# Attention, gated MLP and mixture of experts on one core: unit 2's queries in a buffer of their own, the prelude of ScalarE and TensorE in another order, weights and keys laid out in one piece per partition

## The chip, the cores and the metric

The kernel runs on one core of a Trainium2 chip, in float32. The metric is the device time of one launch in microseconds (us). A profile of one execution was taken as well; its times are counted from the start of its span. TensorE multiplies matrices, VectorE, ScalarE and GpSimd (POOL in the profile) do elementwise work, SyncE (SP) issues nearly all DMAs in one queue, in program order, and 16 DMA engines carry them.

## The reference

```python
def sm_attn(qq, kk, vv):                     # softmax(scale * qq kk^T) vv
    ...
q_d = q.reshape(B, H, Sd, factor, D).mean(axis=3)      # k_d, v_d likewise; factor = 4
out_up = np.repeat(sm_attn(q_d, k_d, v_d), factor, axis=2)
mask = np.abs(pos[:, None] - pos[None, :]) < factor
out_local = ...                              # softmax over the masked scores, times v
attn_out = out_up + out_local                # q, k, v: 2 x 8 x 576 x 64
...
h = x @ w_in                                 # x: 1152 x 512, w_in: 512 x 2048
r = np.maximum(h, 0.0)
g = s * (r * r) + b
x = g @ w_out                                # 2048 x 512
...
for e in range(4):                           # p: normalised domain_probs
    h = np.maximum(x @ w1[e], 0.0)           # 512 x 1024
    out += p[:, e:e + 1] * (h @ w2[e])       # 1024 x 512
```

## The kernel before

The 1152 tokens are six attention units of 192 tokens, three per batch. Of each unit the kernel computes local scores (`scores`, `maxima`, `exps`, `normalise`, `turn`, `copy_turned`, `values`) and the pooled ones (the same names with `pooled_`). `copy_up` brings the pooled result to SBUF, and `sum_up` on VectorE adds the two into x, in blocks of 96 tokens. x is then split into a high part, which ScalarE writes (`x_high`), and a low part, which VectorE gets by subtraction (L894). Every float32 matrix product of the MLP and of the experts is made of three passes, high by high, high by low and low by high. So weights are split too: ScalarE writes `w_hi` (`split_high`, L696) and GpSimd, or VectorE in part of the first tile, `w_lo` (`split_low`, L1053 and L900).

Units 0 and 1 are done ahead of the MLP, in what is called the prelude here, with buffers of their own for each. Unit 2's scores too stand in the prelude, its rest and units 3 to 5 are done between MLP steps by the table `UNIT_AT`. The MLP has four tiles of 288 tokens, each with 16 steps n: an up product (`up_product`, L560), then the down product (`mlp_down`, L581) of two steps before. Its first product is the one with n=0. The experts follow, in tiles of 384 tokens (L560 and L605).

The order on each engine is written out by hand. All engines run their own program and meet at semaphores (`wait_ge`). SyncE's queue loads, in this order, keys and queries of units 0 and 1, pooled values (`v_raw`), values (`v_buf`, `v_buf1`), the first halves of weight chunks 0 and 1 (`load_half`), the columns `s_col` and `b_col`, unit 2's queries, the second halves, chunks 2 and 3, unit 2's values, and further chunks. A weight chunk is 1 MB, 128 partitions by 8 KB; eight slots hold them. Unit 2's queries go to `q_in`, the buffer that unit 0 has used, and `load_queries(2)` waits for unit 0's readers.

The lines that matter: L414 issues `b_col`, L363 the queries (`load_q`), L401 and L403 the keys of batch 0. L706 is `spread_queries`, which copies queries to `q_buf` on ScalarE, two activations a unit; L1031 and L1036 pool them on GpSimd. L731 is `copy_pooled_turned`, L738 `copy_up`, L743 `x_high`. On TensorE L510 is `turn`, L516 `pooled_turn`, L540 `values`, L528 `pooled_values`, L484 `scores`, L501 `pooled_scores`. L955 pools half of batch 0's keys on VectorE, L1016 to L1020 the rest on GpSimd, and its pooled values.

Of the kernel before, what the change touches and what calls it, by code (L numbers as in the profile page):

```python
# [131 lines left out]
def build(nc, q_d, k_d, vwin_d, vpool_d, ident_d, mask_d, win_d, wout_d, s_d, b_d, probs_d, w1_d, w2_d, out_d):  # L132
    ctx = ExitStack()
    with ctx:
        def semaphore(name):
# [173 lines left out]
        def chunk_source(c):  # L309
            if c < MLP_CHUNKS:  # L310
                j = c // 2
                if c % 2 == 0:
                    return win_d.rearrange("(k p) n -> p k n", p=P)[:, :, CHUNK_COLS * j:CHUNK_COLS * (j + 1)]
                return wout_d.rearrange("(f p) n -> p f n", p=P)[:, CHUNK_BLOCKS * j:CHUNK_BLOCKS * (j + 1), :]
# [1 line left out]
            if r < EXPERT_CHUNKS // 2:
                return w1_d[e].rearrange("(k p) n -> p k n", p=P)[:, :, CHUNK_COLS * r:CHUNK_COLS * (r + 1)]
            r -= EXPERT_CHUNKS // 2
            return w2_d[e].rearrange("(f p) n -> p f n", p=P)[:, CHUNK_BLOCKS * r:CHUNK_BLOCKS * (r + 1), :]

        def block_of(slot_tensor, c, fb):
            is_in = c % 2 == 0 if c < MLP_CHUNKS else (c - MLP_CHUNKS) % EXPERT_CHUNKS < EXPERT_CHUNKS // 2
            return slot_tensor[:, :, P * fb:P * (fb + 1)] if is_in else slot_tensor[:, fb, :]
# [37 lines left out]
        def sync_program(e):  # L361
# [27 lines left out]
            def load_keys(unit):  # L389
# [3 lines left out]
                e.dma_start(k_buf[:, :, :], k_d[1, :, :, UNIT * third:UNIT * third + UNIT + 2 * REACH]).then_inc(ld_kbuf, 16)  # L393
# [747 lines left out]
```

## Time and profile before

| what | value |
|---|---|
| median of 3 runs | 677.88 us (677.17 to 681.37) |
| time of the profiled execution | 677.93 us |
| its span | 676.0 us |
| TensorE busy | 648.6 us, 96% of the span |
| VectorE, ScalarE, GpSimd busy | 208.1, 195.2, 147.9 us |
| moved by DMA | 39.34 MB |

The span goes from the first to the last instruction; 1.9 us of the execution lie outside it. Busy time of different engines overlaps.

### The profile page before, as it was taken

To read this page: it belongs to the slowest core of one execution; us is meant where nothing else is said; L and a number is where in the kernel's file an instruction comes from. 1 tells how busy PE (TensorE), PEld (TensorE's weight loads), DVE (VectorE), ACT (ScalarE), POOL (GpSimd) and SP (SyncE) were. 2 spreads that over 40 slices of the span, in tenths; PEclk is the share of its full clock that TensorE was granted. 3 is DMA by queue.
4 is the path that set the end of the run, shared out by engine and by line. 5 is a ranking of instruction groups with operands and counts; after the bars stand their busy time and mean duration, and the time that the engine had idled before them with its cause. 6 is when DMAs were issued, how large, how long until landed. Compare 5 with 4: busy or idle time off the path is not lost.

```text
span 676.0 us, 11298 instructions
## 1 busy us (share of the span) xinstructions
PE 648.6 (96%) x4930; PEld 604.0 (89%) x4930; DVE 208.1 (31%) x406; ACT 195.2 (29%) x420; POOL 147.9 (22%) x130
## 2 busy tenths in 40 slices
PE   3489999999999999999999999999999999999998
PEld 2479999999999999999999999999999999999996
DVE  6375735435443333212121212121111212121212
ACT  3366644434432344322221122221122221111110
POOL 5477830010000045233330033320033320000000
PEclk9799999999999999999999999999999999999999
DMA  8991200200000255100013200013100000001011
GB/s 240 325 336 51 62 25 26 75 14 16 2 1 1 72 180 186 64 0 1 1 62 125 63 0 1 1 62 125 63 0 1 1 0 1 1 2 46 8 40 48
DMA packets 20021, 39.34 MB, mean 58 GB/s; under 512 B 1500, under 2 KB 5212, under 8 KB 19556
## 3 DMA queue, kind: packets, MB, share of 16 engines
q1 hardware_dynamic: 19684, 38.52, 17.4%
q8 instruction: 39, 0.64, 0.4%
q10 hardware_dynamic: 288, 0.10, 0.1%
q14 instruction: 10, 0.08, 0.0%
HBM read 36.26 MB, written 2.36 MB: 57 GB/s over the span
## 4 chain that ended last, share of the span: by engine, by line
PE 92%; SPq 2%; DVE 2%; ACT 2%; DMA 1%; issue 1%; ACTq 0%; DVEq 0%
PE banks L560 44%; PE banks L605 30%; PE banks L581 14%; DMA q_in<-q_dram 1%; SPq L414 1%; PE banks L528 1%; PE banks L540 1%; PE banks L516 1%; PE banks L510 1%; ACT q_buf L706 0%; PE banks L484 0%; PE banks L501 0%; ACT g_hi L796 0%; ACT x L743 0%; DVE banks L919 0%
## 5 line engine op out<-in xcount | busy, mean ns | idle before, releaser
L560 PE MATMUL banks<-x,w_hi 128*128 128x384 f32 (+1 forms) x1280 | 303.4, 323 | 2.8 <-DVE g_lo L921 1.7
L560 PEld LDWEIGHTS banks<-x,w_hi 128*128 128x128 f32 x1280 | 223.1, 188 | 12.7 <-ACT w_hi L696 2.3
L560 PE MATMUL banks<-x,w_lo 128*128 128x384 f32 (+1 forms) x640 | 206.0, 322 | 0.2 <-issue 0.2
L1053 POOL TENSOR_TENSOR w_lo<-w_raw,w_hi 128x512 fp32r<-128x512 f32 x86 | 111.6, 1304 | 339.3 <-ACT w_hi L696 339.3
L1003 DVE SCALAR_TENSOR_TENSOR g_lo<-banks,g_hi 128x384 fp32r<-128x384 f32 x96 | 53.6, 558 | 324.4 <-ACT g_hi L818 324.4
L818 ACT ACTIVATE g_hi<-banks 128x384 fp32r<-128x384 f32 x96 | 47.0, 490 | 326.9 <-PE banks L560 323.0
L560 PEld LDWEIGHTS banks<-x,w_lo 128*128 128x128 f32 x640 | 120.2, 188 | 0.0
L605 PE MATMUL banks<-w_lo,g_hi 128*128 128x512 f32 x288 | 114.0, 396 | 0.0
L605 PE MATMUL banks<-w_hi,g_hi 128*128 128x512 f32 x288 | 113.7, 395 | 0.0
L605 PE MATMUL banks<-w_hi,g_lo 128*128 128x512 f32 x288 | 111.8, 388 | 0.0
L581 PE MATMUL banks<-g_lo,w_hi 128*128 128x288 f32 x256 | 76.4, 298 | 0.0
L581 PE MATMUL banks<-g_hi,w_lo 128*128 128x288 f32 x256 | 75.8, 296 | 0.0
L581 PE MATMUL banks<-g_hi,w_hi 128*128 128x288 f32 x256 | 75.6, 295 | 0.0
L605 PEld LDWEIGHTS banks<-w_hi,g_lo 128*128 128x128 f32 x288 | 54.1, 188 | 12.9
L605 PEld LDWEIGHTS banks<-w_hi,g_hi 128*128 128x128 f32 x288 | 54.0, 187 | 9.1
L605 PEld LDWEIGHTS banks<-w_lo,g_hi 128*128 128x128 f32 x288 | 54.0, 187 | 7.6
L696 ACT ACTIVATE w_hi<-w_raw 128x512 fp32r<-128x512 f32 x96 | 57.7, 623 | 0.0
L919 DVE SCALAR_TENSOR_TENSOR banks<-g_full,s_col,banks 128x288 f32<-128x288 f32 x64 | 33.3, 520 | 70.3 <-ACT g_full L792 69.6
L581 PEld LDWEIGHTS banks<-g_lo,w_hi 128*128 128x128 f32 x256 | 48.2, 188 | 0.0
L581 PEld LDWEIGHTS banks<-g_hi,w_lo 128*128 128x128 f32 x256 | 48.2, 188 | 0.0
L581 PEld LDWEIGHTS banks<-g_hi,w_hi 128*128 128x128 f32 x256 | 48.1, 188 | 0.0
L796 ACT ACTIVATE g_hi<-banks,b_col 128x288 fp32r<-128x288 f32 x64 | 32.1, 501 | 45.9 <-DVE banks L919 45.9
(70 smaller groups left out, 311.2 us busy)
## 6 DMA issues: line engine op xcount, KB each, us to landing
w_raw<-w_dram SPq DMA_DIRECT2D x16, 1024.0 KB
w_raw<-w_in_dram SPq DMA_DIRECT2D x3, 1024.0 KB
w_raw<-w_out_dram SPq DMA_DIRECT2D x3, 1024.0 KB
v_buf<-vwin_dram SPq DMA_DIRECT2D x12, 216.0 KB
q_in<-q_dram SPq DMA_DIRECT2D x6, 384.0 KB, 6.1
v_raw<-vpool_dram SPq DMA_DIRECT2D x4, 576.0 KB
out_dram<-acc SPq DMA_DIRECT2D x9, 256.0 KB, 2.4
k_buf<-k_dram SPq DMA_DIRECT2D x3, 396.0 KB, 4.3
```

The costliest lines, as they stand in the source:

```text
L414: e.dma_start(b_col[:, :], b_d).then_inc(ld_sb, 16)
L510: mm = e.transpose(turned_view(unit)[:, b, w, :], a_loc[:, at:at + P], ident[:, :])
L516: mm = e.transpose(pooled_turned_view(unit)[:, c, w, :], work_of(unit)["a_pool"][:, w, PKEYS * c:PKEYS * (c + 1)], ident[:, :])
L560: mm = e.matmul(h, a[:, k, cols], m, start=(k == 0 and j == 0), stop=(k == KB - 1 and j == 2))
L581: mm = e.matmul(banks[:, d, 0:width], a[:, fb, cols], m[:, 0:width], start=(f == 0 and j == 0), stop=(f == F_BLOCKS - 1 and j == 2))
L605: mm = e.matmul(banks[:, bank, :], a[:, rows], w[:, fb, :], start=(f == 0 and j == 0), stop=(f == E_BLOCKS - 1 and j == 2))
L696: e.activation(block_of(w_hi[i], c, fb), block_of(w_raw[i], c, fb), ACT.Copy).then_inc(w_hi_done, 1)
L796: e.activation(g_hi[bufs][i][:, 0:width], h, ACT.Identity, bias=b_col[:, :]).then_inc(g_hi_done, 1)
L818: e.activation(g_hi[bufs][i][:, :], banks[:, 4 + n % 2, 0:TILE], ACT.Relu).then_inc(relued, 1)
L919: e.scalar_tensor_tensor(h, full, s_col[:, :], h, ALU.mult, ALU.mult).then_inc(squared, 1)
L1003: e.scalar_tensor_tensor(g_lo[bufs][i][:, :], banks[:, 4 + n % 2, 0:TILE], 0.0, g_hi[bufs][i][:, :].bitcast(F32), ALU.max, ALU.subtract).t ...
L1053: e.tensor_tensor(block_of(w_lo[i], c, fb), block_of(w_raw[i], c, fb), block_of(w_hi[i], c, fb).bitcast(F32), ALU.subtract).then_inc(w_lo_ ...
```

## The change

Unit 2's queries get a buffer of their own, `q_in2`, in the memory of x block 2, and a semaphore `ld_q2`. Their load is issued right behind that of unit 1's, with no wait. `sum_up(1)`, which writes x blocks 2 and 3, waits for the readers of `q_in1` and `q_in2` instead. On ScalarE `spread_queries(2)` moves up behind `exps(0)`, `copy_up(0)` down behind unit 1's copies, and `copy_up(1)` up ahead of the first weight splits. On TensorE `pooled_values(0)` moves behind unit 1's turns. The columns are issued by ScalarE's queue. The keys, stored per unit with their borders, and the weights, stored per chunk, lie in DRAM so that a load reads one piece per partition (keys of two or three units at once: one piece per unit); for w_in and w1 the order within the chunk in SBUF changes with it. VectorE pools its half of batch 0's keys in three reductions.

```diff
@@ sync
-            e.dma_start(k_all[0][:, :, 0:first_cols], k_d[0][:, :, 0:first_cols]).then_inc(ld_k0_first, 16)
+            e.dma_start(k_all[0][:, 0, :, :], k_d[0, 0]).then_inc(ld_k0_first, 16)
             load_q(0).then_inc(ld_q, 16)
-            e.dma_start(k_all[0][:, :, first_cols:], k_d[0][:, :, first_cols:]).then_inc(ld_k0_rest, 16)
+            e.dma_start(k_all[0][:, 1:, :, :], k_d[0, 1:].rearrange("u p h s -> p u h s")).then_inc(ld_k0_rest, 16)
             load_q(1).then_inc(ld_q1, 16)
+            load_q(2).then_inc(ld_q2, 16)
...
-            e.dma_start(s_col[:, :], s_d).then_inc(ld_sb, 16)
-            e.dma_start(b_col[:, :], b_d).then_inc(ld_sb, 16)
-            load_queries(2)
...
-                e.dma_start(pick(w_raw[i]), pick(chunk_source(c))).then_inc(ld_w[i], 16)
+                fbs = slice(2 * half, 2 * half + 2)
+                e.dma_start(w_raw[i][:, fbs, :], chunk_source(c)[:, fbs, :]).then_inc(ld_w[i] if half else ld_half[c], 32)
@@ tensor
-            pooled_values(0)
             turn(1)
             pooled_turn(1)
+            pooled_values(0)
@@ scalar
+            e.dma_start(s_col[:, :], s_d).then_inc(ld_sb, 16)
+            e.dma_start(b_col[:, :], b_d).then_inc(ld_sb, 16)
...
             exps(0)
+            spread_queries(2)
             pooled_exps(0)
...
-            copy_up(1)
             x_high(2)
@@ vector
             def sum_up(unit):
                 e.wait_ge(local_out, unit + 1)
                 e.wait_ge(up_copied, unit + 1)
-                if unit == 2:
+                if unit == 1:
+
+                    e.wait_ge(q_spread, 5)
+                    e.wait_ge(pooled_q, 4)
+                elif unit == 2:
...
+            for third in range(UNITS_PER_BATCH):
+                e.tensor_reduce(k_pool[:, own:, UNIT // FACTOR * third:UNIT // FACTOR * (third + 1)],
+                                k_all[0][:, third, own:, REACH:REACH + UNIT].rearrange("p h (s t) -> p h s t", t=FACTOR),
+                                AX.X, ALU.add).then_inc(pooled_k_dve, 1)
@@ host
+    blocks = CHUNK_BLOCKS
+    w_in = inputs["moe_w_in"].reshape(KB, P, F_BLOCKS // blocks, blocks, P).transpose(2, 1, 3, 0, 4)
+    w_out = inputs["moe_w_out"].reshape(F_BLOCKS // blocks, blocks, P, D_MODEL).transpose(0, 2, 1, 3)
```

On ScalarE, behind unit 1's first exponentials, the order of before is as follows. In the names 0 and 1 are the unit's buffers, or the chunk in `w_hi0` and `w_hi1`; `q_buf_95` serves units 0 and 2.

```order
L710 ACTIVATE banks<-banks 128x264
L717 ACTIVATE banks,sum_pool_0_108<-banks,stat_pool_0_107 128x144 x3
L710 ACTIVATE banks<-banks 128x264
L725 ACTIVATE at_0_103<-banks 128x768
L717 ACTIVATE banks,sum_pool_1_132<-banks,stat_pool_1_131 128x144 x3
L706 ACTIVATE q_buf_95<-q_in_94 64x48x16 x2
L731 ACTIVATE at_pool_0_104<-banks 72x768
L738 ACTIVATE up_0_105<-banks 128x192
L725 ACTIVATE at_1_127<-banks 128x768
L731 ACTIVATE at_pool_1_128<-banks 72x768
L743 ACTIVATE x_73<-x_full_74 128x384 x2
L696 ACTIVATE w_hi0_49<-w_raw0_65 128x4x128
```

The same stretch of ScalarE now:

```order
L706 ACTIVATE banks<-banks 128x264
L702 ACTIVATE q_buf_95<-q_in2_123 64x48x16 x2
L713 ACTIVATE banks,sum_pool_0_108<-banks,stat_pool_0_107 128x144 x3
L706 ACTIVATE banks<-banks 128x264
L721 ACTIVATE at_0_103<-banks 128x768
L713 ACTIVATE banks,sum_pool_1_133<-banks,stat_pool_1_132 128x144 x3
L727 ACTIVATE at_pool_0_104<-banks 72x768
L721 ACTIVATE at_1_128<-banks 128x768
L727 ACTIVATE at_pool_1_129<-banks 72x768
L734 ACTIVATE up_0_105<-banks 128x192
L739 ACTIVATE x_73<-x_full_74 128x384 x2
L734 ACTIVATE up_1_130<-banks 128x192
```

The two activations that spread unit 2's queries have moved ahead of both `pooled_exps`, `up_0` behind both units' transposed copies, and `up_1` ahead of the first split.

On TensorE, between unit 0's turns and unit 2's scores, before:

```order
L516 MATMUL banks<-ident_110,a_pool_0_102 72x128 x6
L540 MATMUL banks<-at_0_103,v_buf_97 64x48 x32
L528 MATMUL banks<-at_pool_0_104,v_pool_99 64x48 x16
L510 MATMUL banks<-ident_110,a_loc_1_125 128x128 x6
L516 MATMUL banks<-ident_110,a_pool_1_126 72x128 x6
L540 MATMUL banks<-at_1_127,v_buf1_123 64x48 x32
L528 MATMUL banks<-at_pool_1_128,v_pool_99 64x48 x16
```

and now:

```order
L507 MATMUL banks<-ident_110,a_pool_0_102 72x128 x6
L531 MATMUL banks<-at_0_103,v_buf_97 64x48 x32
L501 MATMUL banks<-ident_110,a_loc_1_126 128x128 x6
L507 MATMUL banks<-ident_110,a_pool_1_127 72x128 x6
L519 MATMUL banks<-at_pool_0_104,v_pool_99 64x48 x16
L531 MATMUL banks<-at_1_128,v_buf1_124 64x48 x32
L519 MATMUL banks<-at_pool_1_129,v_pool_99 64x48 x16
```

Unit 0's pooled values (`at_pool_0`) now stand behind unit 1's transposes.

On SyncE, the queue of loads from unit 1's queries on, before:

```order
L363 DMA q_in1_122<-q_dram 128x768
L405 DMA v_raw00_117<-vpool_dram 72x2048
L406 DMA v_raw01_118<-vpool_dram 72x2048
L366 DMA v_buf_97<-vwin_dram 54x1024 x2
L366 DMA v_buf1_123<-vwin_dram 54x1024 x2
L376 DMA w_raw0_65<-w_in_dram 128x4x256
L376 DMA w_raw1_66<-w_out_dram 128x2x512
L413 DMA s_col_90<-s_dram 128x1
L414 DMA b_col_91<-b_dram 128x1
L363 DMA q_in_94<-q_dram 128x768
L376 DMA w_raw0_65<-w_in_dram 128x4x256
L376 DMA w_raw1_66<-w_out_dram 128x2x512
```

and now:

```order
L357 DMA q_in1_122<-q_dram 128x768
L357 DMA q_in2_123<-q_dram 128x768
L399 DMA v_raw00_117<-vpool_dram 72x2048
L400 DMA v_raw01_118<-vpool_dram 72x2048
L360 DMA v_buf_97<-vwin_dram 54x1024 x2
L360 DMA v_buf1_124<-vwin_dram 54x1024 x2
L370 DMA w_raw0_65<-w_in_dram 128x1024
L370 DMA w_raw1_66<-w_out_dram 128x1024
L370 DMA w_raw0_65<-w_in_dram 128x1024
L370 DMA w_raw1_66<-w_out_dram 128x1024
```

The third load of queries has moved from behind the weight halves and columns to ahead of the pooled values, and the columns are gone from this queue.

## Rows read from the trace of the kernel before

**Rows 1.** The page: totals of TensorE; GB/s moved in 40 equal slices

```profile
PE 648.6 (96%) x4930; PEld 604.0 (89%) x4930; DVE 208.1 (31%) x406; ACT 195.2 (29%) x420; POOL 147.9 (22%) x130
...
GB/s 240 325 336 51 62 25 26 75 14 16 2 1 1 72 180 186 64 0 1 1 62 125 63 0 1 1 62 125 63 0 1 1 0 1 1 2 46 8 40 48
```

**Rows 2.** Table by stage: us, busy us, granted clock, DMA share, GB/s

```profile
0.00:39.80 39.80, 18.20 (x582) 15.10 (x582) 21.44 (x48) 16.00 (x34) 18.98 (x26) 0.87 0.94 285
...
100.00:676.00 576.00, 571.81 (x3837) 531.38 (x3835) 149.09 (x297) 143.90 (x310) 86.92 (x72) 1.00 0.11 38
```

**Rows 3.** Chain of waits, first 110 us: start, us, what

```profile
8.07 8.61 SPq L414
...
16.80 10.03 DMA q_in<-q_dram
...
28.58 0.81 ACT at_pool L731
```

**Rows 4.** TensorE in order of time: start, us, line [idle before, releaser]

```profile
16.84 0.94 PE L501 MATMUL banks<-k_pool,q_pool 128*32 128x144 f32 x23 [1.55 <-issue]
...
20.18 0.85 PE L516 MATMUL banks<-ident,a_pool 128*72 128x128 f32 x6 [1.59 <-DVE a_pool L873]
20.95 1.15 PE L540 MATMUL banks<-at,v_buf 54*64 54x48 f32 x64
29.44 1.95 PE L528 MATMUL banks<-at_pool,v_pool 72*64 72x48 f32 x32 [7.34 <-ACT at_pool L731]
...
35.65 1.14 PE L528 MATMUL banks<-at_pool,v_pool 72*64 72x48 f32 x32
...
39.80 0.50 PE L560 MATMUL banks<-x,w_hi 128*128 128x288 f32 x2 [1.09 <-DVE x L894]
...
44.15 0.50 PE L560 MATMUL banks<-x,w_hi 128*128 128x288 f32 x2 [0.58 <-DVE g_lo L921]
```

**Rows 5.** ScalarE in order of time

```profile
10.14 1.71 ACT L706 ACTIVATE q_buf<-q_in 64x768 f32<-64x768 f32 x2 [3.13 <-DMA q_in<-q_dram]
...
15.32 0.35 ACT L717 ACTIVATE banks<-banks,stat_pool 128x144 f32<-128x144 f32 x1 [3.20 <-DVE stat_pool L845]
...
26.85 1.71 ACT L706 ACTIVATE q_buf<-q_in 64x768 f32<-64x768 f32 x2 [6.34 <-DMA q_in<-q_dram]
...
35.85 1.13 ACT L696 ACTIVATE w_hi<-w_raw 128x512 fp32r<-128x512 f32 x2
...
37.96 1.05 ACT L743 ACTIVATE x<-x_full 128x384 fp32r<-128x384 f32 x2 [0.76 <-DVE x_full L890]
```

**Rows 6.** VectorE in order of time

```profile
22.13 0.61 DVE L873 TENSOR_TENSOR a_pool<-banks,sum_pool 128x432 f32<-128x432 f32 x1
...
35.57 1.03 DVE L894 TENSOR_TENSOR x<-x_full,x 128x384 fp32r<-128x384 f32 x2 [2.54 <-ACT x L743]
37.30 1.15 DVE L890 TENSOR_TENSOR x_full<-banks,up 128x192 f32<-128x192 f32 x4 [0.71 <-ACT up L738]
38.52 1.49 DVE L894 TENSOR_TENSOR x<-x_full,x 128x384 fp32r<-128x384 f32 x2
```

**Rows 7.** Table by short stages

```profile
7.50:10.00 2.50, 1.40 (x96) 1.28 (x96) 2.43 (x4) 0.00 (x0) 1.16 (x2) 1.00 0.98 337
...
25.00:27.50 2.50, 0.00 (x0) 0.00 (x0) 0.00 (x0) 0.65 (x1) 0.60 (x2) 0.50 1.07 365
...
45.00:47.50 2.50, 2.50 (x20) 2.33 (x18) 2.40 (x5) 1.18 (x3) 2.06 (x2) 1.00 1.04 409
```

**Rows 8.** GpSimd in order of time

```profile
8.76 0.82 POOL L1016 TENSOR_TENSOR k_pool<-k_all 128x288 f32<-128x288 f32 x1 [6.54 <-DMA k_all<-k_dram]
...
20.59 1.27 POOL L1020 TENSOR_TENSOR v_pool<-v_pool,v_raw 72x512 f32<-72x512 f32 x1
...
39.61 5.26 POOL L1053 TENSOR_TENSOR w_lo<-w_raw,w_hi 128x512 fp32r<-128x512 f32 x4 [0.48 <-ACT w_hi L696]
```

**Rows 9.** DMA issues: size, us from issue to landing

```profile
b_col<-b_dram SPq DMA_DIRECT2D x1, 0.5 KB, 18.1
```

More of the change, by code:

```diff
@@ L267, in loaded_q @@
         def loaded_q(unit):
-            return q_in1 if unit == 1 else q_in
+            return {1: q_in1, 2: q_in2}.get(unit, q_in)
         def v_of(unit):
@@ L310, in chunk_source @@
             if c < MLP_CHUNKS:
[L311 to L314, printed above, removed]
+                return (win_d if c % 2 == 0 else wout_d)[c // 2]
             e, r = divmod(c - MLP_CHUNKS, EXPERT_CHUNKS)
[L316 to L323, printed above, removed]
+            half = EXPERT_CHUNKS // 2
+            return w1_d[e, r] if r < half else w2_d[e, r - half]
         def x_blocks(part, k, blocks):
@@ L348, in q_loaded @@
         def q_loaded(unit):
-            return 16 * (1 + max(unit - 1, 0))
+            return 16 * (1 + max(unit - 2, 0))
         def v_loaded(unit):
@@ L392, in load_keys @@
                     e.wait_ge(scored, unit)
[L393 removed]
+                e.dma_start(k_buf[:, :, :], k_d[1, third]).then_inc(ld_kbuf, 16)
             def load_values(unit):
@@ L473, in scores @@
                 q, third = q_of(unit), unit % UNITS_PER_BATCH
-                k, k_off = (k_all[0], UNIT * third) if unit < UNITS_PER_BATCH else (k_buf, 0)
+                k = k_all[0][:, third] if unit < UNITS_PER_BATCH else k_buf
                 s, n = s_loc(unit), SUBS * WINS
@@ L693, in split_high @@
                 i = c % SLOTS
-                e.wait_ge(ld_w[i], 32 * (c // SLOTS) + (16 if c < 2 and fb < 2 else 32))
-                e.activation(block_of(w_hi[i], c, fb), block_of(w_raw[i], c, fb), ACT.Copy).then_inc(w_hi_done, 1)
+                if c < 2 and fb < 2:
+                    e.wait_ge(ld_half[c], 32)
+                else:
+                    e.wait_ge(ld_w[i], 32 * (c // SLOTS + 1))
+                e.activation(w_hi[i][:, fb, :], w_raw[i][:, fb, :], ACT.Copy).then_inc(w_hi_done, 1)
             def spread_queries(unit):
-                e.wait_ge(ld_q1, 16) if unit == 1 else e.wait_ge(ld_q, q_loaded(unit))
+                if unit in (1, 2):
+                    e.wait_ge(ld_q1 if unit == 1 else ld_q2, 16)
+                else:
+                    e.wait_ge(ld_q, q_loaded(unit))
                 if unit >= 2:
@@ L1023, in pool_queries @@
             def pool_queries(unit):
-                e.wait_ge(ld_q1, 16) if unit == 1 else e.wait_ge(ld_q, q_loaded(unit))
+                if unit in (1, 2):
+                    e.wait_ge(ld_q1 if unit == 1 else ld_q2, 16)
+                else:
+                    e.wait_ge(ld_q, q_loaded(unit))
                 if unit >= 2:
@@ L1041, in pool_keys @@
                 own = HP // 2 if b == 0 else HP
-                src = k_all[b][:, 0:own, REACH:REACH + SEQ].rearrange("p h (s t) -> p t h s", t=FACTOR)
-                sum_of_four([src[:, t] for t in range(FACTOR)], k_pool[:, 0:own, :], pooled_k)
+                src = k_all[b][:, :, 0:own, REACH:REACH + UNIT].rearrange("p u h (s t) -> p t u h s", t=FACTOR)
+                dst = k_pool[:, 0:own, :].rearrange("p h (u s) -> p u h s", u=UNITS_PER_BATCH)
+                sum_of_four([src[:, t] for t in range(FACTOR)], dst, pooled_k)
             def pool_values(b, kc):
```

49 lines of the change are left out of this document (25 added, 24 removed).

## The prediction

> **What bounds the kernel now.** I read the engine totals first: TensorE is busy 648.6 us of a 676.0 us span, so only its idle or slowed time is to be had [rows 1]. The table by stage says where: from 100 us on it is busy 571.8 of 576.0 us, before 39.80 only 18.2 of 39.8 [rows 2]. Edits that matter must act in these first 40 us, the prelude (attention units 0 and 1, first x blocks, first weight splits).
>
> Next the chain of waits there [rows 3]. It runs along SyncE's issues: that of `b_col` (L414) holds the queue for 8.61 us, so unit 2's queries are issued only at 16.80 and land 10.03 us later, at 26.85. ScalarE has `spread_queries(2)` (two activations, L706, 1.71 us) ahead of `copy_pooled_turned(0)` (L731), so that copy, whose input left TensorE at 21.03, starts at 28.58 [rows 3 to 5]. TensorE stands still 7.34 us before L528, which is written ahead of `turn(1)` and all of unit 1. Between 25 and 27.5 us its granted clock is 0.50, the lower level, after that idleness began at 22.10 [rows 4, 7]; L528 x32 takes 1.95 us at 29.44 but 1.14 at 35.65. The MLP's first product starts at 39.80 [rows 4].
>
> **The new chain, in the change's order.** Unit 2's queries now follow unit 1's, which had landed by 10.14; 384 KB more at 337 GB/s are 1.2 us, so they land near 11.3 [rows 5, 7]. ScalarE spreads them after `exps(0)` (about 0.4 us from 11.85), done by 14.0; its next work begins at 15.32, when the maxima are there [rows 5]. Hidden, with 1.3 us of cover, and nothing holds ScalarE after 20.5 any more.
>
> On TensorE, with durations at the full clock: `values(0)` ends at 22.10 as before; `turn(1)`, six transposes as L516's 0.85, to 22.95; `pooled_turn(1)` 0.85 to 23.8 (VectorE's a_pool for it ends at 22.74); `pooled_values(0)` 1.14, `values(1)` 1.15, `pooled_values(1)` 1.14, less some 0.1 at each seam, where rows overlap: 26.95 [rows 4, 6]. The copies that they need (0.81 us each) end at 21.9, 23.8 and 24.6, GpSimd's pooled values at 21.86, each ahead of use [rows 3, 8]. `copy_up(1)`, short, ends at 27.3. VectorE is through unit 0's x by 27.4 (copy_up(0) at 25.2, four adds 1.15, two subtractions 1.03) and through the first two adds of unit 1 at 28.0 [rows 6]. ScalarE has two weight splits (0.57 each) between `copy_up(1)` and `x_high(2)` now: 28.5, then 0.53 to 29.0 [rows 5]. The subtraction (L894) is 0.52 alone; the pair at 38.52 took 1.49, so a second one cost some 0.5 more there: 29.6 to 30.0. The first product stands at 29.7 to 30.2, against 39.80 [rows 4, 6]. **Term A: -9.8.**
>
> GpSimd comes nearly late instead. Its `w_lo` operations (L1053) take 1.3 us each (5.26 for four), and product n=2 needs the fifth. Before, that was the third of the four from 39.61, done near 43.6, just ahead of n=2 at 44.15 [rows 4, 8]. Now the first can start when ScalarE's first split ends, 27.9; five in a row end at 34.4, some 0.3 later if VectorE holds them up: about 34.65, against 44.15. **Term B: 0.3 of term A is given back, -9.5 in all.** Otherwise n=2 is set by VectorE's g_lo, whose chain begins behind the x subtractions and moves by term A.
>
> That pair of L894, 1.49 us beside GpSimd's splits and 1.03 without them, is the row on which the two engines are seen to hinder each other [rows 6, 8]. The Trainium skill (SBUF — State Buffer, SBUF: two separate sides) makes it an exclusive lock: a VectorE operation with two SBUF inputs and a GpSimd operation wait for each other's whole instruction. By that both subtractions stand in the row of five splits, which would end near 35.5, and the time would be 668.8.
>
> **One piece per partition.** Keys were read in pieces of 792 and 1536 bytes, weights in 2 KB (1 KB in the first halves of w_in); now 3168 bytes and 8 KB (4 KB for halves). From 7.5 to 10 us the engines moved 337 GB/s at a share of 0.98, in the stretch with batch 1's keys, 9312 bytes a piece, 409 GB/s [rows 7]. GpSimd waits for the keys until 8.76 [rows 8]; the 1.55 MB up to there are 4.6 us at 337 GB/s and 3.8 at 409. So the prelude starts 0 to 0.8 us earlier. VectorE's one pooling reduction of keys becomes three over the same elements, beside GpSimd's three adds: at most two more starts, hidden. I take the middle. **Term C: -0.4.** The Trainium skill (DMA: Bandwidth & Descriptors, Specifications) puts the smallest transfer for line rate at 512 bytes; by it no old piece was too small, term C is 0, and the time 668.4. For the weights I count no gain: they are not waited for.
>
> **What the queue must still deliver.** Ahead of `values(0)` now lie 1188 KB of keys, 1152 queries, 1152 v_raw, 432 v: 4.0 MB. The page's slices (16.9 us each) give 240, then 325 GB/s: 4.0 MB at 16.8 us on average over the DMA engines [rows 1]. A late engine is bounded by 20.95, when L540 started with no DMA wait, plus 1.2 for the queries [rows 4]. TensorE comes there at 20.7: a cost of 0 to 1.4, and I take 0. The values of unit 1 follow 0.4 MB later and are needed at 24.7. The first weight halves end at 5.5 MB, 21.5 us on average; `b_col`, queued behind them before, landed at 8.07 + 18.1 = 26.2, so at worst 27.4 with the queries [rows 1, 3, 9]. I take 24.5; needed at 27.3. The second halves come 2.9 us later (1 MB at 365 GB/s), needed near 29.5 [rows 7]. Then 512 KB are used per product pair of over 3 us, and arrive in half that. The two columns cost ScalarE two issues ahead of its waits for queries: hidden. The new wait ahead of VectorE's `sum_up(1)` is for the spread and the pooling of unit 2's queries, which lie in x blocks 2 and 3. GpSimd pools them right behind its 21.86, some 2.3 us; VectorE comes at 27.4: free unless GpSimd is 3 us late, and behind it would stand the x subtractions and `maxima(2)`. In the chip, weight operands of 4 x 128 become 512 in a row; both forms alternate already within L1053's 5.26 us for four: nothing.
>
> **Sum.** -9.5 - 0.4 = -9.9 us. The profiled run took 677.93, its span 676.0, and the median of the runs is 677.88, so the bases agree: **668.0 us**. About 1%, 6.8 us, is what a measurement of this kernel can tell from no change.
>
> **Rivals.**
> 1. *Weights late.* L414's 8.61 us no longer throttle SyncE, and the queries go ahead of the weights, while the engines move but 240 GB/s on average up to 16.9 us [rows 1, 3]. If the halves land 2 to 5 us after 27.3, ScalarE's split, GpSimd's five and the products follow one for one: 670 to 673. Against it stands the average above. Chance 0.14.
> 2. *The half clock stays.* If TensorE still gets 0.50 over part of the prelude, for 7 us of its chain there or for the first products, it loses up to 3.5 us: 670.5 to 672.5. For it: the prelude's mean clock is 0.87 and TensorE is busy less than half of it [rows 2]. Against: the clock fell in the idle stretch from 22.10, which the new order fills. Chance 0.10.
> 3. *More than forecast.* TensorE's gap of 1.55 us ("issue") inside unit 1's pooled scores [rows 4] closes as well: 664.5 to 666. Chance 0.09.
> 4. *Slower.* Without that stall the DMA engines that v_raw and v (72 and 54 partitions) leave out run ahead into whole chunks, and take bandwidth from those that carry everything. To lose the gain the halves must land at 37.2, 11 us after 26.2; from that point it is slower, 679 to 686. The 240 GB/s show that few engines can bind; a loss so large shows nowhere. Chance 0.03.
> 5. *The queries were not the wait*: something else holds L731, and the time stays near 677. In ScalarE's rows only its own queue stands before it [rows 5]. Chance 0.02.
>
> **How the numbers follow.** The forecast keeps 0.62 (666 to 670, with the ends of term C and of the v loads). The range, 665.0 to 673.0, takes in rivals 1 and 2 and most of 3. Faster by over 1% (below 671.1) is the forecast, rival 3 and under half of 1 and 2: 0.80; within 1% the rest of these and rival 5, 0.16; slower 0.04, rival 4 and a little for what I don't see.
>
> **What would show it.** Right: no DMA wait of ScalarE after 12 us; unit 0's L528 behind `pooled_turn(1)` near 23.8; clock 1.00 from 20 to 35 us; first product at 29 to 30.5, n=2 at 34 to 35; and behind the first product a stretch of 636.2 us as before (676.0 less 39.80). Wrong: ScalarE idle before its first weight split (rival 1), 0.50 in the windows (rival 2), a gap ahead of `values(0)`, or another length behind the first product, which I take as fixed.

## Result and profile after

The changed kernel took 674.09 us by median (672.02 to 675.98, 10 runs) beside 678.34 us for the kernel before (677.17 to 681.85, 10 runs). The ratio is 0.993, 95% interval 0.9914 to 0.9946: faster by 0.7%, within the 1% band, and above the forecast range of 665 to 673. The profiled execution took 672.67 us with a span of 670.6, against 677.93 and 676.0.

The prelude in the changed kernel. First TensorE in order of time; the columns are those of [rows 4]:

```profile
18.16 0.87 PE L501 MATMUL banks<-ident,a_loc 128*128 128x128 f32 x6 [0.94 <-DVE a_loc L862]
20.91 1.49 PE L507 MATMUL banks<-ident,a_pool 128*72 128x128 f32 x6 [1.88 <-DVE a_pool L871]
22.33 1.96 PE L531 MATMUL banks<-at,v_buf 54*64 54x48 f32 x64
24.23 1.54 PE L501 MATMUL banks<-ident,a_loc 128*128 128x128 f32 x6
25.56 1.49 PE L507 MATMUL banks<-ident,a_pool 128*72 128x128 f32 x6
26.97 1.40 PE L519 MATMUL banks<-at_pool,v_pool 72*64 72x48 f32 x32
28.30 1.15 PE L531 MATMUL banks<-at,v_buf 54*64 54x48 f32 x64
29.38 1.14 PE L519 MATMUL banks<-at_pool,v_pool 72*64 72x48 f32 x32
...
33.51 0.50 PE L550 MATMUL banks<-x,w_hi 128*128 128x288 f32 x2 [1.06 <-ACT w_hi L689]
...
38.93 0.50 PE L550 MATMUL banks<-x,w_hi 128*128 128x288 f32 x2 [1.03 <-DVE g_lo L923]
```

The stall of 7.34 us is gone, as is ScalarE's wait for unit 2's queries. But the five groups from L507 at 20.91 to L519 at 26.97 add up to 7.9 us where rows at the full clock give 4.9, and unit 0's `pooled_turn` (L507) starts at 20.91, later than its 20.18 of before [rows 4]. Product n=2 starts at 38.93 (44.15 before).

The table by short stages (us; busy us of TensorE, its weight load, VectorE, ScalarE, GpSimd; granted clock; DMA share; GB/s):

```profile
5.00:7.50 2.50, 0.80 (x38) 0.61 (x42) 2.21 (x7) 0.84 (x1) 0.00 (x0) 1.00 0.78 252
20.00:22.50 2.50, 1.59 (x14) 1.09 (x14) 2.33 (x8) 1.23 (x7) 2.42 (x2) 0.65 1.07 251
22.50:25.00 2.50, 2.50 (x68) 2.41 (x69) 0.89 (x3) 0.75 (x1) 2.26 (x5) 0.50 0.97 331
25.00:27.50 2.50, 2.50 (x20) 1.97 (x20) 0.00 (x0) 1.23 (x2) 0.00 (x0) 0.50 1.00 392
```

The clock falls to the lower level in spite of the new order, earlier than before (0.50 at 25 to 27.5 then [rows 7]), after TensorE's idle 1.88 us ahead of L507. GpSimd, ScalarE and VectorE of the same execution:

```profile
8.85 0.82 POOL L1019 TENSOR_TENSOR k_pool<-k_all 128x288 f32<-128x288 f32 x1 [6.62 <-DMA k_all<-k_dram]
```

```profile
11.91 1.71 ACT L702 ACTIVATE q_buf<-q_in 64x768 f32<-64x768 f32 x2
```

```profile
14.32 0.17 DVE L843 TENSOR_SCALAR stat_pool<-stat_pool 128x3 f32<-128x3 f32 x1
...
18.65 1.28 DVE L843 TENSOR_SCALAR stat_pool<-stat_pool 128x3 f32<-128x3 f32 x1
...
30.07 1.09 DVE L896 TENSOR_TENSOR x<-x_full,x 128x384 fp32r<-128x384 f32 x2
31.07 1.14 DVE L892 TENSOR_TENSOR x_full<-banks,up 128x192 f32<-128x192 f32 x4
32.38 2.42 DVE L896 TENSOR_TENSOR x<-x_full,x 128x384 fp32r<-128x384 f32 x2 [0.16 <-ACT x L739]
```

Keys are no earlier (8.76 before [rows 8]). L843 is an operation on 3 numbers a partition. It took 0.17 us at 14.32, where GpSimd was idle; beside GpSimd's sums of `v_raw` it took 1.28 and made `a_pool` late. The same operation of the kernel before had lost less there:

```profile
18.48 0.72 DVE L845 TENSOR_SCALAR stat_pool<-stat_pool 128x3 f32<-128x3 f32 x1
```

The subtraction of x (L896) took 2.42 us for the pair beside GpSimd's row of splits, 1.49 before [rows 6].

### The profile page after: what moved, and what is told of

It is laid out like the page before. It is cut to its first block, busy times and chain, and to the rows that moved or that the text cites. A ratio compares the mean times of both kernels' runs of the same rounds, so it can differ in the third digit from the quotient of the medians.

```text
span 670.6 us, 11300 instructions
## 1 busy us (share of the span) xinstructions
PE 649.7 (97%) x4930; PEld 604.6 (90%) x4930; DVE 209.4 (31%) x408; ACT 195.7 (29%) x420; POOL 148.3 (22%) x130
## 4 chain that ended last, share of the span: by engine, by line
PE 93%; DVE 3%; ACT 1%; DMA 1%; issue 1%; POOL 0%; SPq 0%; ACTq 0%; DVEq 0%; POOLq 0%
PE banks L550 45%; PE banks L595 30%; PE banks L571 14%; DMA k_all<-k_dram 1%; PE banks L531 1%; PE banks L519 1%; PE banks L507 1%; PE banks L475 1%; PE banks L492 1%; PE banks L501 1%; DVE x L896 0%; ACT g_hi L794 0%; ACT x L739 0%; DVE banks L921 0%; ACT q_buf L702 0%
## 5 line engine op out<-in xcount | busy, mean ns | idle before, releaser
L921 DVE SCALAR_TENSOR_TENSOR banks<-g_full,s_col,banks 128x288 f32<-128x288 f32 x64 | 33.3, 520 | 69.9 <-ACT g_full L790 69.3
```

Source lines behind the costliest of these rows:

```text
L921: e.scalar_tensor_tensor(h, full, s_col[:, :], h, ALU.mult, ALU.mult).then_inc(squared, 1)
```

## The experiments

Eighteen more measurements were made, three of them repeats, in batches on one chip each, with the kernel before (678 to 679 us by median) in every batch. All but `layout_only` and `order_only` start from the changed kernel.

**Batch 1.** `again` is the changed kernel once more.

> The changed kernel once more, as the base for the others on the same chip, with a second profile. Its 10 runs spread from 672.0 to 676.0 us where 0.3% was usual, so a second trace may show what varies. All theories: median 673 to 675 us, first MLP product near 33.5 us. If the half clock is what varies, a run with a mean granted clock of 1.000 should be the fastest; if something else does, not.

Measured: 673.21 us (672.9 to 674.67), ratio 0.9907 (0.9878 to 0.9936), span 670.8. The granted clock alone doesn't sort the runs: of the ten of the changed kernel, the two with a mean clock of 1.000 took 675.6 and 674.62 us, the fastest, 672.02, had 0.995. The repeat's trace is read below, where the second batch's keys are discussed.

`cols_on_sync`:

```diff
@@ scalar
-            e.dma_start(s_col[:, :], s_d).then_inc(ld_sb, 16)
-            e.dma_start(b_col[:, :], b_d).then_inc(ld_sb, 16)
@@ sync, behind load_chunk(3)
+            e.dma_start(s_col[:, :], s_d).then_inc(ld_sb, 16)
+            e.dma_start(b_col[:, :], b_d).then_inc(ld_sb, 16)
```

> The two columns of 128 pieces of 4 bytes go from ScalarE's queue to SyncE's, behind weight chunk 3. Theory 'columns': on a second queue beside the keys they held the DMA engines up (252 GB/s from 5 to 7.5 us, where before had 327), so without them batch 0's keys land about 0.8 us earlier, GpSimd starts at 8.0 instead of 8.85 us, and the kernel gains 0.5 to 0.8 us. Rival 'pieces': the rate there is the pieces' or the engines' own, the keys still land at 8.7 and the time is the same.

Measured: 673.11 us, ratio 0.99 (0.9867 to 0.9933). GpSimd's first row and the window 5 to 7.5 us:

```profile
7.48 0.83 POOL L1019 TENSOR_TENSOR k_pool<-k_all 128x288 f32<-128x288 f32 x1 [5.26 <-DMA k_all<-k_dram]
```

```profile
5.00:7.50 2.50, 0.79 (x38) 0.61 (x42) 2.21 (x7) 0.84 (x1) 0.02 (x1) 1.00 1.03 417
```

The keys come 1.4 us earlier, more than the 0.8 expected, and the time does not follow: TensorE then stands still without a releaser, "issue", for 2.30 us at 16.40 and 3.55 at 32.18.

`filled`: 18 transposes of TensorE behind `scores(0)` and 10 behind `turn(0)`, whose results nobody reads.

```diff
@@ tensor, behind scores(0); the same with 10 behind turn(0)
+            for _ in range(18):
+                e.transpose(banks[:, 6, 384:512], ident[:, :], ident[:, :])
```

> TensorE gets 18 more transposes of the identity, whose result nobody reads, behind the local scores of unit 0 (it sits idle 3.4 us there), and 10 more behind turn(0) (idle 1.9 us). Theory 'clock': the half clock from about 21 to 27.5 us costs the chain 2.9 us (L507, L531, L501, L507 and L519 took 7.9 us where full-clock rows give 4.9); filled, the clock stays at 1.00, the first product comes at 30.5 to 31.5 us instead of 33.5, and the kernel gains 2 to 3 us. Rival 'order': the chain waits on VectorE and ScalarE, so the first product moves by less than 1 us even at the full clock.

Measured: 675.61 us (672.93 to 676.74), ratio 0.9935 (0.9906 to 0.9965). The clock was 1.00 from 2.5 to 35 us, and the durations were those of my forecast. All the same nothing was gained, beside 673.21 us of `again`:

```profile
22.06 1.15 PE L531 MATMUL banks<-at,v_buf 54*64 54x48 f32 x64 [1.40 <-DMA v_buf<-vwin_dram]
...
30.80 0.56 PE L519 MATMUL banks<-at_pool,v_pool 72*64 72x48 f32 x12 [2.01 <-issue]
...
37.00 0.70 PE L492 MATMUL banks<-k_pool,q_pool 128*32 128x144 f32 x6 [3.77 <-issue]
```

`values(0)` waited 1.40 us for its load, then came pauses of 1.04, 2.01 and 3.77 us. Behind the last the clock fell (0.50 from 37.5 us on).

`splits_behind`: ScalarE's first two `split_high` behind `x_high(3)`, so that GpSimd's row starts later.

```diff
@@ scalar
-            split_high((0, 0))
-            split_high((1, 0))
             x_high(2)
             x_high(3)
+            split_high((0, 0))
+            split_high((1, 0))
```

> ScalarE makes the first two weight splits behind x_high(3) instead of ahead of x_high(2), as the kernel before did in part, so that GpSimd's splits start 1 us later. Theory 'lock': VectorE's pair of x subtractions took 2.42 us because GpSimd ran beside it, 1.09 without; here it takes 1.1 to 1.5 and ends near 32.8 instead of 34.8 us; but GpSimd's fifth split then ends near 38.5, so the n=2 product comes at 38 to 38.6 instead of 38.9: a gain of 0.3 to 0.9 us. Rival 'start': the pair is slow by itself, nothing is gained and GpSimd's later start costs up to 1 us.

Measured: 673.67 us, ratio 0.9911 (0.9878 to 0.9944). VectorE and GpSimd:

```profile
34.01 1.09 DVE L896 TENSOR_TENSOR x<-x_full,x 128x384 fp32r<-128x384 f32 x2
```

```profile
35.16 7.46 POOL L1060 TENSOR_TENSOR w_lo<-w_raw,w_hi 128x512 fp32r<-128x512 f32 x6 [6.62 <-ACT w_hi L689]
```

The pair takes 1.09 instead of 2.42, so GpSimd's row was its cost. The first product waits longer for its weights (it comes 4.3 us behind the last pooled values, 3.0 in the changed kernel), but `squared_relu` of n=2 on VectorE (L921) comes 13.6 us behind them instead of 14.2: about half of the 1.3 us is kept. It doesn't show in the time of this profile, in which `values(0)` waited for its load longer than anywhere else, and the second batch's keys came late (see below):

```profile
24.89 1.96 PE L531 MATMUL banks<-at,v_buf 54*64 54x48 f32 x64 [3.37 <-DMA v_buf<-vwin_dram]
```

**Batch 2.** `layout_only` is the kernel before with the one-piece layout of keys and weights alone; `order_only` is the changed kernel with the old layout (old pieces, one pooling reduction of keys). Between them they hold the whole diff.

> The kernel before with the one-piece layout alone: queries of unit 2, orders and columns as before. Theory 'columns': with no columns on a second queue the keys land near 7.5 us instead of 8.6, so GpSimd starts at 7.5 instead of 8.76, and the chain up to pooled_turn(0) (L516 at 20.18) moves 0.5 to 1.2 us forward. The wait for the queries stays, but SyncE's stall at b_col shrinks with the number of pieces (the 8.61 us), so they may land at 20 to 24 us instead of 26.85: 672 to 676 us. Rival 'pieces do nothing': keys at 8.6, queries at 26 to 27, 677 to 679 us.

Measured: 677.13 us (675.14 to 678.18, 10 runs), ratio 0.997 (0.9948 to 0.9991).

> The changed kernel with keys and weights laid out as before in DRAM and on the chip; buffer, orders and the columns' queue as changed. If the layout does nothing, this is the changed kernel: 673 to 674.5 us. If the small pieces matter, keys land later than 8.7 us, the first weight halves later than 26.3, and the time is 675 to 677.

Measured: 675.8 us (673.75 to 679.39, 10 runs), ratio 0.9973 (0.9954 to 0.9992). The two ratios multiply to 0.994, near the 0.993 of both. GpSimd's first row in each, layout first:

```profile
7.47 0.84 POOL L1007 TENSOR_TENSOR k_pool<-k_all 128x288 f32<-128x288 f32 x1 [5.24 <-DMA k_all<-k_dram]
```

```profile
9.79 0.82 POOL L1027 TENSOR_TENSOR k_pool<-k_all 128x288 f32<-128x288 f32 x1 [7.56 <-DMA k_all<-k_dram]
```

So the layout alone brings the keys 1.3 us earlier (8.76 before), and the columns on ScalarE's queue take that away again.

`filled_few`: instead of 28 transposes, nine wide products of 396 columns as filler (six behind `scores(0)`, three behind `turn(0)`), fewer instructions for the same cover.

```diff
@@ tensor
+            for _ in range(6):
+                e.matmul(banks[:, 7, 0:396].rearrange("p (h s) -> p h s", h=2), ident[:, :], k_all[0][:, 0, 0:2, :], start=True, stop=True, skip_group_check=True)
```

> As filled, but the idle stretches are filled with 9 wide products of 396 columns in place of 28 transposes, so TensorE has 18 more rows of work instead of 56. The run with 28 kept the clock at 1.00 until 35 us and still gained nothing: TensorE stood 2.0 and 3.8 us in gaps that nothing released, each ending 1.3 to 1.6 us after a 16 KB packet of the instruction queue. Theory 'instructions': those gaps take the clock's place; with fewer added instructions they shrink, the first product comes at 31 to 33 us, and the kernel is 670.5 to 673 us. Rival 'clock alone': the clock stays at 1.00, there are no gaps, 670 to 671. Rival 'neither': 673 to 675.

Measured: 674.19 us, ratio 0.9943 (0.9921 to 0.9965), with pauses of 2.74 us at 30.71 and 1.74 at 36.71.

`chunks_held`:

```diff
@@ sync
+            load_values(2)
             load_chunk(2)
             load_chunk(3)
-            load_values(2)
```

> SyncE loads unit 2's values ahead of chunks 2 and 3, so its wait for local_out holds these 2 MB back until about 22 us. Theory 'instructions behind bulk loads': with the engines less loaded until then, v_raw and v land earlier (GpSimd's first v_raw sum at 14.0 instead of 14.7 to 15.6, L531 at 20 instead of 21.2 to 22.3), and TensorE's gap near 29 us stays below 0.5 us: first product at 31 to 32.5 us, 671 to 672.5 us. Rival 'few engines': v_raw and v are bound by the 12 and 9 engines that carry them whatever the others do, nothing moves before 22 us, chunks 2 and 3 come later and the time is 673 to 675.

Measured: 672.49 us, ratio 0.9913 (0.9897 to 0.993).

**Batch 3, the second batch's keys.** `keys_first` and `keys_behind` move one load on SyncE's queue, the latter behind `load_queries(3)` and `load_keys(3)`:

```diff
@@ sync, keys_first
-            e.wait_ge(x_summed, 2 * WINS)
-            load_chunk(7)
             e.wait_ge(scored, 3)
             e.wait_ge(pooled_k, 1)
             e.wait_ge(pooled_k_dve, UNITS_PER_BATCH)
             e.dma_start(k_all[1][:, :, :, :], k_d[1].rearrange("u p h s -> p u h s")).then_inc(ld_k1, 16)
+            e.wait_ge(x_summed, 2 * WINS)
+            load_chunk(7)
```

> The changed kernel with the second batch's keys issued ahead of MLP chunk 7 on SyncE's queue, nothing else. In the earlier repeat of the changed kernel the prelude ended 1.9 us earlier than in the profile of the changed kernel, and yet the spans are 670.8 and 670.6: GpSimd waited 2.34 us for the second batch's keys, which came at 52.43, so its part of the weight splits fell beside VectorE's x subtraction at 57.10 (2.73 us for the pair, 1.09 without), and TensorE waited 1.81 us at 63.21. Theory 'floor': the first 50 us of DMA set when these keys land, so no gain of the prelude beyond some 5.4 us can be kept. With the keys one chunk (1 MB, some 2.6 us) earlier, GpSimd's first addition of them shows no DMA wait or a short one, the wait at 63 us is gone, and the span is 668.0 to 669.5 where the prelude is as fast as in the repeat, 670.5 where it is as slow as in the first profile: median 671 to 673, 1 to 2 us under the unchanged changed kernel. Rival 'prelude alone': what is lost is lost ahead of 40 us, the later wait is noise: median 673 to 674, and the DMA wait on the keys moves to chunk 7.

> The changed kernel with the second batch's keys issued one step later, behind unit 3's queries and keys (780 KB, some 2.0 us at the rates of these traces). It doubles the suspected cost. Theory 'floor': GpSimd's first addition of these keys starts near 54.4, its splits fall beside VectorE's subtraction in every run, TensorE waits 2 to 4 us between 58 and 66 us, and the span is 672.5 to 674.5: median 675 to 677. Rival 'prelude alone': within 0.5 us of the changed kernel, 673 to 674.

Measured: 672.5 us (ratio 0.9911, 0.9883 to 0.9939) and 675.24 us (0.995, 0.9931 to 0.997): 2.7 us apart on the same chip, with intervals that just overlap. GpSimd and VectorE in `keys_behind`, then VectorE in `keys_first`:

```profile
55.67 1.50 POOL L1019 TENSOR_TENSOR k_pool<-k_all 128x576 f32<-128x576 f32 x1 [2.56 <-DMA k_all<-k_dram]
```

```profile
60.36 2.73 DVE L896 TENSOR_TENSOR x<-x_full,x 128x384 fp32r<-128x384 f32 x2
63.01 1.78 DVE L902 TENSOR_TENSOR w_lo<-w_raw,w_hi 128x512 fp32r<-128x512 f32 x1
```

```profile
57.95 1.09 DVE L896 TENSOR_TENSOR x<-x_full,x 128x384 fp32r<-128x384 f32 x2
```

`keys_first_chunks_held` has both edits, `keys_first_held_cols` those and the columns of `cols_on_sync`.

> The second batch's keys ahead of chunk 7 and unit 2's values (which wait on TensorE) ahead of chunks 2 and 3: the kernel with held chunks reached 672.49, and showed the same wait, 0.69 us at 63.03 behind keys that GpSimd waited 1.11 us for. Theory 'floor': both gains add up, span 668 to 669.5, median 670.5 to 672. Rival: nothing beyond the kernel with held chunks, 672 to 673.

> The kernel before this one in the list, with the two column vectors on SyncE's queue behind chunk 3 as well: first batch's keys 1.4 us earlier at GpSimd (7.48 against 8.9 in the earlier trace), so unit 0's chain starts earlier. If instruction supply is what takes the place of every wait removed in the prelude, TensorE shows an idle stretch that nothing released, of 1 to 3.5 us, between 15 and 40 us, and the median is that of the kernel before it in the list within 1 us (671 to 672.5). If the keys are worth what they come earlier, 669 to 670.5.

Measured: 671.67 us (0.9904, 0.9878 to 0.993) and 672.85 us (0.9919, 0.9891 to 0.9946). In the second the earlier keys are once more paid with pauses, of 2.69 us at 16.98 and 3.81 at 33.62.

**Batch 4, bulk loads held.** `bulk_held` is `keys_first_chunks_held` with one wait; `bulk_held_short` waits for `local_out` 2 instead; `best_again` is `keys_first_chunks_held` unchanged.

```diff
@@ sync
             load_values(2)
+            e.wait_ge(scored, 3)
             load_chunk(2)
```

> The best kernel so far (second batch's keys ahead of chunk 7, unit 2's values ahead of chunk 2), and MLP chunks 2 and later issued only when unit 2's scores are done, near 31 us, so that no bulk load runs from about 28 to 33 us. Theory 'bulk loads delay the instructions': the 16 KB instruction packet comes earlier, and TensorE's pause inside unit 2's score products, 2.83 us in the kernel without the hold, is under 1 us; the first MLP product comes 2 us earlier. What the hold costs behind that depends on chunk 2, needed near 39 us. Median 669 to 671.5 if chunks and keys still come in time, up to 674 if the keys come late. Theory 'instruction supply is late by itself': the pause stays at 2.5 to 3 us with the DMA engines idle around it; the median is that of the kernel without the hold or up to 3 us more.

> The same with a shorter hold: chunks 2 and later wait for unit 1's local value products, near 26.4 us, so the DMA engines run dry for 1 us or less near 27.5 to 28.5. Theory 'bulk loads delay the instructions': pause of 1 to 2.5 us, median 670.5 to 672. Theory 'late by itself': pause 2.5 to 3 us, median 671 to 673.

> Second batch's keys ahead of chunk 7 and unit 2's values ahead of chunks 2 and 3, unchanged, for comparison on this chip: 671 to 673 by median, pause of 0.3 to 1 us if TensorE's clock has fallen to half between 20 and 27 us, 2.8 us if it has not.

Measured: 672.53, 671.97 and 672.54 us, ratios 0.9917, 0.9896 and 0.9907, all within each other's intervals. Both holds lost the pause of 2.83 us that `keys_first_chunks_held` had in batch 3 (none, and 0.26 us), but each had slack ahead of it: clock 0.58 from 20 to 22.5 us in the first; in the second, before the hold began, a pause of its own, the longest of all:

```profile
21.61 1.67 PE L493 MATMUL banks<-k_pool,q_pool 128*32 128x144 f32 x23 [5.18 <-issue]
```

And `best_again`, without a hold, had no pause either, at a clock of 0.52, 0.50 and 0.62 from 20 to 27.5 us. By median the hold alone gained nothing. That left the cause open, and batch 5 was made for it.

**Batch 5, filler with and without the hold.** `few_and_hold` is `bulk_held` with the nine wide products of `filled_few`; `few_no_hold` is the same without the wait on `scored`; the third repeats the first.

> The keys first, unit 2's values ahead of chunk 2, chunks 2 and later held until unit 2's scores are done, and nine wide products of TensorE as filler (their results are not used), which keep its clock full. Theory 'bulk loads delay the instructions': TensorE's pause near 28 to 31 us, 2.74 us in the kernel with the filler alone, is under 1 us at a granted clock of 1.00. Theory 'late by itself': the pause is 2.3 to 3.5 us, though the DMA engines move less than 300 GB/s around it.

> The same without the hold of chunks 2 and later. Both theories: a pause of 2.3 to 3.5 us near 28 to 31 us, as in the kernel with the filler alone.

> The kernel with filler and hold once more, because a single profile can be helped by a slack of chance ahead of the pause: the same as for its first run.

Measured: 670.95 us (670.65 to 671.25, 2 runs; ratio 0.9867, 0.9813 to 0.9921), 674.99 us (674.68 to 676.35, 4 runs; 0.9951, 0.9931 to 0.9972) and 671.51 us (671.42 to 671.61, 2 runs; 0.9876, 0.9823 to 0.9929). TensorE in the kernel without the hold, then with it:

```profile
31.45 0.45 PE L519 MATMUL banks<-at_pool,v_pool 72*64 72x48 f32 x2 [2.49 <-issue]
...
37.61 0.54 PE L550 MATMUL banks<-x,w_hi 128*128 128x288 f32 x2 [2.08 <-issue]
```

```profile
32.56 0.50 PE L551 MATMUL banks<-x,w_hi 128*128 128x288 f32 x2 [1.11 <-ACT w_hi L695]
35.10 0.50 PE L551 MATMUL banks<-x,w_hi 128*128 128x288 f32 x2 [0.71 <-POOL w_lo L1066]
37.95 0.51 PE L551 MATMUL banks<-x,w_hi 128*128 128x288 f32 x2 [1.03 <-DVE g_lo L929]
```

and the stage from 27.5 to 30 us of each, in the same order:

```profile
27.50:30.00 2.50, 1.46 (x58) 1.28 (x50) 2.04 (x6) 1.05 (x2) 0.00 (x0) 1.00 1.09 315
```

```profile
27.50:30.00 2.50, 2.48 (x115) 2.13 (x108) 2.25 (x7) 1.49 (x4) 0.00 (x0) 1.00 0.60 185
```

With the hold no row of TensorE's between 9 and 66 us has an "issue" wait, at a clock of 1.00 from 20 to 35 us, and the first product of the MLP comes at 32.56 with 8.1 us of filler work still in TensorE's rows. The spans are 669.4 and 669.3 us, against 672.5. By median this is the fastest version that ran. Its lead over the others (ratios 0.9867 and 0.9876 against 0.9896 and more, on few runs and another chip) isn't settled: the profile of `bulk_held`, the same hold without filler, has a shorter span, 668.4 us, among runs from 670.41 to 674.9. The lead over the kernel without the hold, 3.5 to 4 us on the same chip, is settled.

## Why the prediction was wrong

The forecast for the profiled execution was 668.0 us, its time 672.67: 4.7 us too much, and all of it stands at n=2, which I had at 34.65 less 0.4 and which started at 38.93. Behind it the span had 631.7 us left, before 631.9: that the rest is fixed held in this execution. The step that cost most is "with durations at the full clock", 2.8 of the 4.7 us. By the steps:

- **Term A, the stall goes: right in its mechanism, mis-sized.** Spread hidden at 11.91 (forecast behind 11.85), no DMA wait of ScalarE after it, unit 0's L519 behind `pooled_turn(1)`: as forecast. But first product at 33.51 instead of 29.7 to 30.2, so the term was -6.3, not -9.8. Of that miss, 0.6 us is unit 0's chain, late through VectorE beside GpSimd (L843, 1.28 where before had 0.72), which I had put "at 22.10 as before". 2.8 us is the step "with durations at the full clock": the clock fell, which was rival 2, to which I gave 0.10. From the last value products to the first MLP product both forecast and trace have 3.0 us.
- **Term B, n=2 behind GpSimd's fifth split: wrong.** The limit was VectorE. The pair of L896 beside the splits took 2.42 where I took 1.49 from the row of before, and from there to `g_lo` it is 4.0 us as before: 0.7 of the miss. The Trainium skill (SBUF — State Buffer, SBUF: two separate sides), the rule of the exclusive lock, had both engines in one row; the trace agrees with the lock (2.42 and 1.09 with and without GpSimd), but the delay that counted fell on VectorE: the fifth split ended about 6.8 us after the first began (an estimate, from 8.11 for six), as I had it.
- **Term C, -0.4 for longer pieces: wrong, +0.1.** Not because pieces don't matter: `layout_only` brought the keys to 7.47. The step that failed is "the two columns cost ScalarE two issues: hidden". Two loads of 128 pieces of 4 bytes on a second queue, beside the keys, brought the rate from 5 to 7.5 us to 252 GB/s where SyncE's queue alone has 417, and the keys to 8.85. That is 1.4 us. The Trainium skill (DMA: Bandwidth & Descriptors, Specifications) wants at least 512 bytes for line rate; by it the old pieces of 792 bytes were long enough. The trace of `layout_only` differs (423 GB/s from 5 to 7.5 us, 327 before), and the measurement decides. The pieces of 4 bytes are far below that figure.

These five parts (0.5 at the keys, 0.6 in unit 0's chain, 2.8 by the clock, 0 up to the first product, 0.7 at L896) are 4.6 of 4.7 us. The remaining 1.4 us up to the median of 674.09 is that the profiled execution was one of the faster ones. What made the others slower wasn't profiled; loads are one candidate, as GpSimd's first sum of `v_raw` started at 14.73 us here and at 18.40 in `splits_behind`, which has the same order of loads.

**The half clock alone doesn't explain the time.** `filled` takes it away up to 35 us and gains nothing. The experiments show three limits behind it that my sum didn't have or put at 0.

*Unit 0's values come late.* I had bounded their load ("a cost of 0 to 1.4, and I take 0"). In the changed kernel's profile `values(0)` didn't wait, because TensorE itself came late, at 22.33. In ten of the seventeen other profiles that have the new order it waited 0.27 to 3.37 us for `v_buf` (1.07 in `again`, 1.40 in `filled`, 2.11 in `keys_first`). So this term isn't 0 once the chain ahead of it is on time.

*TensorE's instructions come late.* In the kernels whose clock was full from 22.5 to 27.5 us and whose bulk loads weren't held, TensorE stood still for 2.0 to 3.8 us inside unit 2's score products or just ahead of them (`order_only`, `filled`, `filled_few`, `few_no_hold` and all four of batch 3). In `chunks_held` and `again`, with 0.50 from 22.5 to 25 us, it was 0.36 and 0.98; in `splits_behind`, with 0.50 from 25 to 27.5, 0.63; in the changed kernel and in `best_again`, slowed up to 27.5, nothing. `cols_on_sync` doesn't fit the order: 0.69 from 22.5 to 25 us and yet 3.55. The trace's list of DMA packets has packets of 16 KB on the instruction queue, and each such pause ends 1.2 to 1.7 us behind the end of one (in `few_no_hold` packets from 28.95 to 30.15 and from 35.05 to 36.14, work again at 31.45 and 37.61). With the hold the same packets start at 26.85 and 30.56, and in the repeat at 26.57 and 30.02, and the pauses are gone. In all three profiles with this hold the later of the two starts at 29.9 to 30.6, in the fourteen of the new order without a hold at 33.5 to 38.9. Shown, then: bulk loads delay the packets, and the delay cost 3 to 4 us in this prelude once it ran at the full clock. Bulk loads aren't all that sets them: in the changed kernel the earlier of the two started at 25.98, at a DMA share of 1.00, which helps to explain why it shows no pause. Behind a pause the clock fell again (to 0.50 from 32.5 to 35 us in `keys_first`), so the pauses also bring back what the filler had removed.

The 1.55 us "issue" of before [rows 4], my rival 3, belongs to the same kind. It did close in the changed kernel (no row of TensorE's in the prelude has such a wait), without the time of rival 3; it was 2.42 in `layout_only` and 2.30 in `cols_on_sync`, where the keys came earlier.

*The second batch's keys set a floor.* The repeat reached n=2 some 1.9 us earlier than the first profile (VectorE's L921, the first operation of `squared_relu`, for n=2 at 42.81 against 44.73), and had lost it all, and 1.1 us more, at n=6 (61.46 against 60.34), of which 0.9 came back later. GpSimd, VectorE and TensorE in the repeat:

```profile
52.43 1.48 POOL L1019 TENSOR_TENSOR k_pool<-k_all 128x576 f32<-128x576 f32 x1 [2.34 <-DMA k_all<-k_dram]
57.81 3.18 POOL L1060 TENSOR_TENSOR w_lo<-w_raw,w_hi 128x512 fp32r<-128x512 f32 x2
```

```profile
57.10 2.73 DVE L896 TENSOR_TENSOR x<-x_full,x 128x384 fp32r<-128x384 f32 x2
59.76 1.78 DVE L902 TENSOR_TENSOR w_lo<-w_raw,w_hi 128x512 fp32r<-128x512 f32 x1
```

```profile
63.21 0.51 PE L550 MATMUL banks<-x,w_hi 128*128 128x288 f32 x2 [1.81 <-DVE g_lo L923]
```

GpSimd waits for the keys, so its two splits come beside VectorE's subtraction, and all of them get slower (2.73 for 1.09, 1.78 for 0.69, GpSimd's two 3.18 for 2.6). In the first profile GpSimd came at 51.96 with no wait, just behind the keys. The distance of these two L921 is 15.6 to 16.3 us where GpSimd doesn't wait for the keys and 17.6 to 19.7 where it waits 1.1 to 2.7 us (`again`, `order_only`, `splits_behind`, `chunks_held`, `keys_behind`). With the keys ahead of chunk 7 it is 16.3, 15.9 and 15.6 us in batch 3 (a wait of 0.72 in the first). So "another length behind the first product, which I take as fixed" failed too, where the prelude was faster: even with every term of mine right, the keys in their old place would have taken some 2 us back, an estimate from these distances.

In the table L921 stands for that operation whatever its line in the kernel (L919 before). Later pauses aren't in it: 1.23 us at 36.71 in `again`, 1.21 at 37.58 in `chunks_held`, 1.12 at 38.00 in `keys_first_chunks_held`, 2.08 in `few_no_hold`.

| kernel | clock 22.5 to 25 us | longest "issue" pause, 20 to 35 us | L921 of n=2 | to L921 of n=6 | span |
|---|---|---|---|---|---|
| before | 0.99 (idle) | none | 49.95 | 15.6 | 676.0 |
| changed | 0.50 | none | 44.73 | 15.6 | 670.6 |
| changed, `again` | 0.50 | 0.98 | 42.81 | 18.7 | 670.8 |
| `order_only` | 1.00 | 3.00 | 44.04 | 18.9 | 672.0 |
| `chunks_held` | 0.50 | 0.36 | 43.70 | 17.6 | 670.4 |
| `keys_first_chunks_held` | 1.00 | 2.83 | 42.61 | 15.9 | 668.7 |
| `bulk_held` | 1.00 | none | 42.70 | 15.6 | 668.4 |
| `few_no_hold` | 1.00 | 2.49 | 46.61 | 15.7 | 672.5 |
| `few_and_hold` | 1.00 | none | 43.74 | 15.6 | 669.4 |

Of my rivals, weights late (1) didn't show: ScalarE's first split at 30.80 waited for nothing. Left open: why the clock fell at 20 us in some executions and not in others (`keys_first` stood idle 2.11 us ahead of `values(0)` and kept 1.00), what sets when an instruction packet is asked for, and whether the filler adds anything to the hold: by median the hold gained 3.5 to 4 us beside the filler and nothing without it. No kernel was made with hold, columns on SyncE's queue and an order of splits that spares VectorE together.

## What to carry to other kernels

When a long stall is removed from a start-up phase, list what arrives at fixed times whatever the engines do: bulk loads due later, and the instructions themselves. A stall gives both of them time, and a gain is kept only up to the next of them. Put the load that an engine needs next ahead of bulk that is needed later, and leave the DMA engines a gap where a busy engine must be fed instructions; and take durations at the clock that the idle stretches left in the chain allow, not at the best one in the trace.

## What the runs showed of the hardware

- Instruction packets of 16 KB stand in the trace's list of DMA packets beside the bulk loads, and come later while those run. Two kernels that differ in a hold of the bulk loads alone: with the engines at a share of 0.91 and 1.09 from 25 to 30 us the packets came 2.1 and 4.5 us later than at 0.65 and 0.60 (28.95 and 35.05 against 26.85 and 30.56 us), and TensorE paused for 2.49 and 2.08 us. Once, in `bulk_held_short`, a pause of this kind was 5.18 us.
- Two loads of 512 bytes in pieces of 4, on ScalarE's queue, brought the rate beside them from 417 to 252 GB/s in the stretch from 5 to 7.5 us.
- An operation of VectorE on 3 numbers a partition took 0.17 us alone and up to 1.28 beside GpSimd's additions; the subtraction pair 1.09 alone and 2.4 to 2.7 beside GpSimd, once 3.57 (`order_only`).
- Filler work that kept the clock at 1.00 up to 30 us or longer gained nothing alone (675.61 us in `filled`). Holding the bulk loads beside such filler gained 3.5 to 4 us of median (670.95 and 671.51 against 674.99).
